# Attention, experts and a rational layer on one core: gates by slot, low parts of the output weight on VectorE

## The edit

Rows are stored without the gate. The gates go to a DRAM table of one word per token, are gathered by the same index as the rows, and ScalarE applies them to the gathered rows. The first expert's rows are not scaled; its output is multiplied by a row of gates instead, made by a matmul of ones with a diagonal. The low part of `w_out` is made by VectorE, in halves, and ScalarE makes both of the first two high parts ahead of the last expert. Some pieces of the first block change their slice. The last slice's sums and its VectorE work stand in another order.

```diff
-            if t <= NT - LAST:
-                e.activation(xt[t % 2][:, :], rows_bank(t)[:, :], ACT.Copy).then_inc(s_x, 1)
-                return
-            e.wait_ge(s_gt, 2 * t + 2)
...
-        def act_scale(t):
...
+            e.activation(xt[t % 2][:, :], rows_bank(t)[:, :], ACT.Copy).then_inc(s_x, 1)
+            if t >= NT - LAST:
+                e.activation(xtH[t - (NT - LAST)][:, :], rows_bank(t)[:, :], ACT.Copy).then_inc(s_xh, 1)
...
             dve_crowd()
             dve_first_half(2 * WC - 1)
+            for t in range(late, NT):
+                dve_gate(t)
...
+        def pool_gates(x, dst, s_gate):
+
+            e = nc.gpsimd
+            e.wait_ge(s_gd, 32)
+            for s, n in enumerate(ROWS):
+                c = x * ST + s
+                e.indirect_dma_start(dst[0:n, s:s + 1], None, gdram[:, :],
+                                     bass.IndirectOffsetOnAxis(ap=index[0:n, c:c + 1], axis=0)).then_inc(s_gate, 16)
+
+        def act_weigh(r, i, par):
+
+            e = nc.scalar
+            e.wait_ge(r.xd, (i * 2 + (par + 1)) * (NMAIN * 16))
+            e.wait_ge(r.gd, (i * 2 + par) * (NMAIN * 16))
+            for s, n in enumerate(ROWS):
+                e.activation(xd[0:n, s, :], xd[0:n, s, :], ACT.Copy, scale=gate_of[par][0:n, s:s + 1]).then_inc(r.xg, 1)
...
         def pe_x(r, i, par):
 
             e = nc.tensor
-            e.wait_ge(r.xd, (i * 2 + (par + 1)) * (NMAIN * 16))
+            e.wait_ge(r.xg, (i * 2 + par) * NMAIN)
...
+            if isinstance(i, int) and i + par == 0:
+                e.tensor_tensor(yt[b][:, :, :], down_pair[b][:, :, 0:W], yt[b][:, :, :], ALU.add).then_inc(s_scale0, 1)
+                e.wait_ge(s_scale0, b + 2)
+                e.tensor_tensor(xs[:, m:m + n, bass.ds(start, W)], yt[b][:, :, :],
+                                scale0[:, None, :].to_broadcast([P, 2, W]), ALU.mult).then_inc(r.ys, n)
+                return
...
-                for c in range(2, WC):
-                    act_hH(r, i, par, c)
+                act_hH(r, i, par, 2)
+                act_weigh(r, *following(i, par))
+                act_hH(r, i, par, 3)
...
-        def pool_wout_ready(r, c):
-
-            e = nc.gpsimd
+        def dve_wout_ready(r, c, part):
+
+            e = nc.vector
             e.wait_ge(r.woH, c + 1)
-            cols = slice(c * OQ, (c + 1) * OQ)
+            cols = slice(c * OQ + part * OQ // 2, c * OQ + (part + 1) * OQ // 2)
...
             act_hH(r, i, par, 2)
-            act_wout_ready(ready, 1)
             act_hH(r, i, par, 3)
             act_win_ready(ready, 0)
+            act_win_ready(ready, 1)
             act_yt(r, i, par, 0, 2)
-            act_win_ready(ready, 1)
...
             start = dve_start(r, i, par)
+            dve_win_ready(ready, 1)
             dve_y(r, i, par, 0, 2, start)
-            dve_win_ready(ready, 1)
...
+            for n in (LASTN - 2, LASTN - 1):
+                step(n, 2)
             e.wait_ge(s_g, LASTN + 1)
             for s in range(TB // 2):
                 step(LASTN, s).then_inc(s_m2, 1)
+            step(LASTN - 2, 3)
             e.wait_ge(s_g, LASTN + 2)
-            for s in range(TB // 2, TB):
-                for n in (LASTN - 2, LASTN - 1):
-                    step(n, s)
-                step(LASTN, s).then_inc(s_m2, 1)
+            step(LASTN, 2).then_inc(s_m2, 1)
+            step(LASTN - 1, 3)
+            step(LASTN, 3).then_inc(s_m2, 1)
...
-            if n in (5, 6):
-                dve_win_late(2, n - 5)
-            elif n in (9, 11):
-                dve_win_late(3, (n - 9) // 2)
+            if n in (4, 5):
+                dve_win_late(2, n - 4)
+            elif n in (7, 9):
+                dve_win_late(3, (n - 7) // 2)
+            elif n in (8, 10):
+                dve_wout_late(2, (n - 8) // 2)
+            elif n in (13, 15):
+                dve_wout_late(3, (n - 13) // 2)
...
-                if t >= 2:
-                    store_x(t - 2)
+                if t >= 1:
+                    store_x(t - 1)
...
             e.wait_ge(main.xd, 16 * NMAIN)
             store_x(NT - 1)
+            e.wait_ge(s_gt, 2 * NT)
+            e.dma_start(gdram[1:NTOK + 1, :].rearrange("(t p) o -> p (t o)", p=P), gate_all[:, :],
+                        allow_slow_non_contiguous=True).then_inc(s_gd, 16)
```

More of the change, by code:

```diff
@@ L61, in build_program @@
     LAST = 3
+    gdram = nc.dram_tensor("gdram", (NTOK + 1, 1), F32, kind="Internal").ap()
     table = nc.dram_tensor("table", (NTOK, 4), U32, kind="Internal").ap()
@@ L106, in build_program @@
         crowd = sb(ctx, "crowd", [P, 1], I32)
+        gate0 = sb(ctx, "gate0", [P, NMAIN])
+        gate_of = [sb(ctx, f"gate_of{i}", [P, NMAIN]) for i in range(2)]
         T0 = sb(ctx, "T0", [P, 2, KD * FE], F32R)
@@ L163, in build_program @@
         lg_all = sb(early, "lg_all", [P, NT, E])
-        ex = sb(early, "ex", [P, E])
+        ex = [sb(early, f"ex{i}", [P, E]) for i in range(2)]
+        spread = sb(early, "spread", [P, W])
+        scale0 = sb(early, "scale0", [P, W])
         hot_all = sb(early, "hot_all", [P, NT, E], BF16)
@@ L207, in build_program @@
         s_st, s_se, s_sz = (sem(n) for n in ("s_st", "s_se", "s_sz"))
-        s_y, s_xT, s_xp, s_x, s_xs = (sem(n) for n in ("s_y", "s_xT", "s_xp", "s_x", "s_xs"))
-        s_xh, s_xd = sem("s_xh"), sem("s_xd")
+        s_y, s_xT, s_xp, s_x = (sem(n) for n in ("s_y", "s_xT", "s_xp", "s_x"))
+        s_xh, s_gd, s_g0, s_spread, s_full, s_scale0 = (sem(n) for n in ("s_xh", "s_gd", "s_g0", "s_spread", "s_full", "s_scale0"))
         s_lg, s_lc, s_pick, s_hot, s_xl = (sem(n) for n in ("s_lg", "s_lc", "s_pick", "s_hot", "s_xl"))
@@ L350, in y_free @@
                 e.wait_ge(s_x, NT - LAST + 1)
+                e.wait_ge(s_xh, 1)
         def pe_query_state(t):
@@ L447, in pe_x_late @@
             e = nc.tensor
[L448 to L451, removed]
+            e.wait_ge(s_xl, i + 1)
             e.wait_ge(s_fit, 2 * i + 2)
@@ L621, in act_gate @@
             e.wait_ge(s_pick, 3 * t + 1)
-            wait(e, s_gs, t)
-            e.activation(ex[:, :], lg_all[:, t, :], ACT.Exp, scale=-1.0, bias=mx_all[:, t:t + 1]).then_inc(s_ex, 1)
+            wait(e, s_gs, t - 1)
+            e.activation(ex[t % 2][:, :], lg_all[:, t, :], ACT.Exp, scale=-1.0, bias=mx_all[:, t:t + 1]).then_inc(s_ex, 1)
         def dve_gate(t):
@@ L628, in dve_gate @@
             e.wait_ge(s_ex, t + 1)
-            e.tensor_reduce(gsum_all[:, t:t + 1], ex[:, :], AX.X, ALU.add).then_inc(s_gs, 1)
+            e.tensor_reduce(gsum_all[:, t:t + 1], ex[t % 2][:, :], AX.X, ALU.add).then_inc(s_gs, 1)
             e.wait_ge(s_gs, t + 1)
@@ L828, in act_tile @@
                 act_first_half(t - SPLIT_FROM)
-            if t >= 2:
-                act_scale(t - 2)
             if t >= 1:
@@ L858, in dve_last_tiles @@
                 dve_first_half(c)
-            dve_gate(late)
             dve_index0()
@@ L869, in dve_last_tiles @@
             dve_logits_apart(late + 2)
-            dve_gate(late + 1)
             dve_place(late + 1)
@@ L904, in __init__ @@
                 self.xd, self.xt, self.xH, self.xL = (sem(f"{tag}_{n}") for n in ("xd", "xt", "xH", "xL"))
+                self.gd, self.xg = sem(f"{tag}_gd"), sem(f"{tag}_xg")
                 self.mm1, self.hH, self.hL = (sem(f"{tag}_{n}") for n in ("mm1", "hH", "hL"))
@@ L961, in pool_x_gather, with dve_spread, pe_scale0, dve_scale0 @@
                                      bass.IndirectOffsetOnAxis(ap=index[0:n, c:c + 1], axis=0)).then_inc(r.xd, 16)
+        def pool_gates(x, dst, s_gate):
[11 more added lines that the diff above has]
+                e.activation(xd[0:n, s, :], xd[0:n, s, :], ACT.Copy, scale=gate_of[par][0:n, s:s + 1]).then_inc(r.xg, 1)
+        def dve_spread():
+            e = nc.vector
+            e.wait_ge(s_g0, 16 * NMAIN)
+            e.memset(causal, 1.0).then_inc(s_spread, 1)
+            for s, n in enumerate(ROWS):
+                a = s * P
+                e.tensor_scalar(spread[0:n, a:a + n], ident[0:n, 0:n], gate0[0:n, s:s + 1], None, ALU.mult).then_inc(s_spread, 1)
+        def pe_scale0():
+            e = nc.tensor
+            e.wait_ge(s_spread, 1 + NMAIN)
+            for s, n in enumerate(ROWS):
+                a = s * P
+                last = e.matmul(bank[6][:, a:a + n], causal[0:n, :], spread[0:n, a:a + n], start=True, stop=True)
+            last.then_inc(s_full, 1)
+        def dve_scale0():
+            e = nc.vector
+            e.wait_ge(s_full, 1)
+            e.tensor_copy(scale0[:, :], bank[6][:, 0:W]).then_inc(s_scale0, 1)
         def pool_low_rows(i):
@@ L966, in pool_low_rows @@
             t = NT - LAST + i
-            e.wait_ge(s_xs, t + 1)
+            e.wait_ge(s_x, t + 1)
             e.wait_ge(s_xh, i + 1)
             e.tensor_tensor(xtL[i][:, :], xt[t % 2][:, :], xtH[i][:, :].bitcast(F32), ALU.subtract).then_inc(s_xl, 1)
[L971 to L978, removed]
         def pool_x_stored():
```

(75 more changed lines are left out.)

17 lines of the change are left out of this document (1 added, 16 removed).

## The computation

```python
# stage one: decayed attention, B=2 H=8 S=768 D=64
state = gamma * state + einsum('bhd,bhe->bhde', k[:, :, t], v[:, :, t])
y[:, :, t] = scale * einsum('bhd,bhde->bhe', q[:, :, t], state)
# stage two: 1536 tokens of 512, 8 experts with 1024 hidden units, capacity 384
logits = x @ w_gate
expert_idx = argmax(logits, axis=1)
probs = exp(logits - max); probs /= probs.sum(-1) + 1e-09
gate_w = probs[arange(N), expert_idx]
h = maximum(einsum('ecd,edf->ecf', disp, w1), 0.0)
y = einsum('ecf,efd->ecd', h, w2)
out[i] = gate_w[i] * y[expert_idx[i], pos[i]]      # kept tokens only
# stage three: 2048 hidden units
h = x @ w_in
P = a[0] + a[1] * h + a[2] * h**2 + a[3] * h**3
Q = 1.0 + abs(b[0]) * abs(h) + abs(b[1]) * h**2
return (P / (Q + 1e-6)) @ w_out
```

## Where the time went without the edit

| what | value |
|---|---|
| median of 3 runs | 540.23 us (540.23 to 542.34) |
| the profiled execution | 541.07 us |
| its span | 539.3 us |
| PE busy | 511.8 us (95%) |
| VectorE (DVE) busy | 435.9 us (81%) |
| ScalarE (ACT) busy | 328.0 us (61%) |
| GpSimd (POOL) busy | 99.5 us (18%) |

### One profiled run, no edit

The page is one execution under the profiler, slowest core; times in us unless marked ns, Lnnn a source line. Parts: engine busy times, 40 slices in busy tenths (PEclk is TensorE's granted clock), DMA queues, the critical chain, the costliest instruction groups (busy, mean ns, idle before and its releaser), DMA issues. The chain is left out here.

```text
span 539.3 us, 9055 instructions
## 1 busy us (share of the span) xinstructions
PE 511.8 (95%) x3296; PEld 440.8 (82%) x3296; DVE 435.9 (81%) x823; ACT 328.0 (61%) x524; POOL 99.5 (18%) x99
## 2 busy tenths in 40 slices
PE   7998979999999999987999898999999999999994
PEld 6887869999999999977787676888888888888883
DVE  3678878896786876975699999988798988888793
ACT  2576746585575575754568584667565657565651
POOL 3533432383110110033000422003000002000002
PEclk9999999999999999988999999999999999999999
DMA  9999973997847649530400000002000001000001
GB/s 193 224 283 214 281 258 100 374 336 229 289 163 267 212 165 313 186 126 1 159 2 0 0 2 0 1 0 80 1 1 0 1 0 42 38 0 1 0 1 78
DMA packets 61004, 62.31 MB, mean 116 GB/s; under 512 B 41377, under 2 KB 41889, under 8 KB 60962
## 3 DMA queue, kind: packets, MB, share of 16 engines
q1 hardware_dynamic: 57346, 54.56, 33.0%
q0 software_dynamic: 2496, 6.84, 3.7%
q10 hardware_dynamic: 1120, 0.35, 0.3%
HBM read 55.43 MB, written 6.32 MB: 114 GB/s over the span
## 5 line engine op out<-in xcount | busy, mean ns | idle before, releaser
L951 DVE TENSOR_TENSOR T<-raw,T 128x1024 fp32r<-128x1024 f32 x60 | 73.9, 1261 | 24.8 <-ACT T L945 24.8
L945 ACT ACTIVATE T<-raw 128x1024 fp32r<-128x1024 f32 x60 | 60.5, 1068 | 27.9 <-PE yrows L1055 27.9
L1048 PE MATMUL up_low<-x2H,T 128*128 128x512 f32 x172 | 67.5, 393 | 4.5 <-DVE pa L1708 3.4
L1049 PE MATMUL up_low<-xsL,T 128*128 128x512 f32 x172 | 67.5, 392 | 0.0
L1050 PE MATMUL up_low<-x2H,T 128*128 128x512 f32 x172 | 66.9, 389 | 0.0
L1675 ACT ACTIVATE sq<-up_low 128x512 f32<-128x512 f32 x43 | 25.5, 593 | 58.4 <-PE up_low L1050 58.2
L1695 DVE SCALAR_TENSOR_TENSOR wa<-sq,coef,wa 128x512 f32<-128x512 f32 (+1 forms) x49 | 36.1, 736 | 27.3 <-ACT wa L1677 27.3
L1687 ACT ACTIVATE rc<-wa,cst 128x512 f32<-128x512 f32 (+1 forms) x49 | 35.1, 717 | 31.2 <-DVE wa L1695 28.5
L1769 POOL DMA_INDIRECT out_dram<-xs,rec x12 | 12.9, 1071 | 196.1 <-ACT xs L1757 192.7
L1054 PE MATMUL middle<-hHL,T 128*128 128x448 f32 x128 | 43.4, 393 | 3.1 <-DVE hHL L1127 3.1
L1048 PEld LDWEIGHTS up_low<-x2H,T 128*128 128x128 f32 x172 | 32.3, 188 | 13.4 <-issue 5.9
(11 more groups left out here) (216 smaller groups left out, 1343.7 us busy)
## 6 DMA issues: line engine op xcount, KB each, us to landing
raw<-in_moe_w_dram SPq DMA_DIRECT2D x14, 2048.0 KB, 9.7
raw<-in_moe_w_dram SPq DMA_DIRECT2D x8, 512.0 KB, 4.7
w_out_raw<-in_moe_w_out_dram SPq DMA_DIRECT2D x4, 1024.0 KB, 9.2
qin<-in_q_dram SPq DMA_DIRECT2D x12, 256.0 KB, 5.4
kin<-in_k_dram SPq DMA_DIRECT2D x12, 256.0 KB, 5.5
vin<-in_v_dram SPq DMA_DIRECT2D x12, 256.0 KB, 5.8
xbuf<-xt SPq DMA_DIRECT2D x12, 256.0 KB, 3.8
w_in_raw<-in_moe_w_in_dram SPq DMA_DIRECT2D x1, 2048.0 KB, 7.9
```

The costliest lines, as they stand in the source:

```text
L945: e.activation(WT[w][:, 0, cols], raws[par][:, w, cols], ACT.Copy).then_inc(r.wH[w], 1)
L951: e.tensor_tensor(WT[w][:, 1, cols], raws[par][:, w, cols], WT[w][:, 0, cols].bitcast(F32), ALU.subtract).then_inc(r.wL[w], 1)
L1048: nc.tensor.matmul(out_, aL, bH, start=start, stop=False)
L1049: nc.tensor.matmul(out_, aH, bL, start=False, stop=False)
```

## Expected

TensorE, busy 511.8 of 539.3 us, was taken as the bound, so only its waits pay. Gains of -7 us against a 6 us wait gave -1 us; with some more gain likely, 538.5 us, range 533.5 to 543.5.

## Measured

The edit cost 0.86% of the run time.

The changed kernel takes 545.62 us (544.88 to 545.9, four runs) against 540.47 us for the kernel before on the same chip: a ratio of 1.0086, 95% interval 1.006 to 1.0111. The profiled execution took 545.9 us, with a span of 544.1 us.

A forecast was written before the change was run, and what follows sets the result against it.

The forecast's parts named there:

- one new chain: Ahead of the second expert's transposes: gates stored, gathered and applied after the index; TensorE waits some 6 us, once.
- a little more gain: First block: some more gain likely where GpSimd (Pool) no longer disturbs VectorE; no size given.
- index cast to the gates' store: Gate chain, first part: VectorE ends the gates about 3 us after the index cast.
- store to landing: Gate chain: storing 1536 single words may need some 7 us, set beside a query load's 1024 packets in 5.4 us.
- both gathers and landing: Gate chain: two gathers and their landing cost about 4.5 us, judged by the earlier row gathers.
- scaling, to the transposes: Gate chain, last part: scaling the gathered rows costs 1 us; rows ready about 15.5 us after the cast.
- Moving the low parts of `w_out` from GpSimd to VectorE: First block: eight more subtractions on nearly full VectorE, but Pool's competing work goes; counted as +0.5 us.
- Moving the ScalarE copy (`woH`): Last expert's hidden low parts: a weight copy between two evictions, wait 3.1 us; moving it gives about 2 us.
- Stage one: Without scaling there, about 2.5 us back: the 2.2 us low-row wait at its end and a little ScalarE delay.
- The earlier second subtraction for `w_in`: Doing the second w_in subtraction earlier gives about 1 us.
- The alternated last sums: Last sums: nine matmuls no longer stand behind the last gL, which gives about 2 us.
- The strongest way to slower: Word-wise store takes 10 us or more behind weight loads and VectorE limits the first block: about 545 us.

## Afterwards

### Why the prediction of 538.5 us was wrong

The prediction was -7 us of gains and +6 us for one new chain, the gates' way through DRAM to the gathered rows: -1 us in sum, and 538.5 us with a little more gain where GpSimd no longer disturbs VectorE; its range was 533.5 to 543.5 us. The measured time is 545.62 us, 0.9% slower than before.

**Main cause.** The gates of all tokens are stored as 1536 single words and must be gathered and applied before the second expert's rows are transposed. TensorE waits 12.8 us there, once, and its clock falls to 1.2 GHz meanwhile, which costs about 1.7 us more. With the gates stored in 128 runs of 48 bytes (the index was left as it is, so rows get other tokens' gates) and the first two experts leaving their gates out and not waiting for them, the kernel took 530.76 us, a ratio of 0.9802 to the kernel before, against 1.0086 with the chain: the chain is worth 0.0284 of 540.5 us, 15.3 us (12 to 19 us by the two intervals).

**The step that failed: the size of the new chain.** It was named as the one thing against the change and put where it is, but its price was 6 us and it measured 12.8 us. By terms:

| term | predicted, us | measured, us |
|---|---|---|
| index cast to the gates' store | 3 | 2.3 |
| store to landing | 7 | 10.2 |
| both gathers and landing | 4.5 | 8.4 |
| scaling, to the transposes | 1 | 1.4 |
| sum | 15.5 | 22.3 |

The store was priced by the packets of a 256 KB query load, 1024 in 5.4 us. By their count alone 1536 would take 8.1 us (an estimate, 5.4 x 1536 / 1024), so the 7 us were below the prediction's own rule, and that load's packets are 256 bytes long and go the other way. Single words written to DRAM took 10.2 us here and 12.6 us in another run; with runs of 48 bytes the same 6 KB landed in 3.2 us. The Trainium skill, "DMA: Bandwidth & Descriptors", section "Why small descriptors are slow (HBM only)", says that small descriptors pay fixed costs per packet and per DMA operation; both layouts are small, and the runs here agree in that the one with a twelfth of the pieces lands in a third of the time. That these costs are what fills the 10.2 us, no run shows.

The gathers were priced by the row gathers before. From the start of the first issue to landing those took up to 5.4 us (85.44 to 90.87), not 4.5, and they landed 2.3 us after their last issue. The prediction overlooked what leaves together with the gate gathers. The weight load waits for the rows. The rows landed late beside the single words: 9.3 us after their issue in the changed kernel, and 9.9 us with the first two experts not waiting for their gates. So the load left at 98.33 us instead of 90.87, in the same instant as the gate gather. With the loads held until the gates were in, the gates landed 1.7 us after their gathers instead of 6.2 us. With runs of 48 bytes and held loads together the wait was 1.8 us and the kernel took 534.51 us, a ratio of 0.9883.

**The clock was left out.** No term stood for what an idle TensorE costs after the wait. The granted clock was 0.50 from 99 to 111 us, and the transposes took 1.76 us instead of 0.93.

**The gains were larger than said, and partly for another reason.** The prediction had 7 us. With the gate chain out of the way the rest measured -2% (0.974 to 0.9864), about 10.7 us of 541.78. Behind the second expert's transposes the two traces give -3.65 us up to the blocks and -7.55 us in the blocks.

- Moving the low parts of `w_out` from GpSimd to VectorE was counted as 0.5 us of loss. This was the wrong sign. With it alone undone the blocks took 6.1 us longer (270.64 against 264.58 us). The kernel as a whole then took 559.71 us, a ratio of 1.0376 against 1.0086, but that is more than the move is worth: the two large subtractions of GpSimd ran one behind the other in the last experts there, and did not in the kernel before. In the first block of the kernel before, GpSimd's subtractions made VectorE's work longer than VectorE's own versions do. These are two of VectorE's groups between 295 and 328 us (us busy, mean ns), and a part of the timelines there:

```profile
L1735 DVE SCALAR_TENSOR_TENSOR zero<-pa,ab,zero 128x512 f32<-128x512 f32 x5 | 8.0, 1595 | 0.0
L1742 DVE TENSOR_TENSOR gL<-zero,rc 128x512 fp32r<-128x512 f32 x5 | 6.4, 1285 | 0.0
```

```profile
295.52 6.80 POOL L1475 TENSOR_TENSOR woL<-w_out_raw,woH 128x1024 fp32r<-128x1024 f32 x2 [45.75 <-ACT woH L1468]
...
296.60 0.67 DVE L1702 TENSOR_TENSOR pa<-pa,sq 128x512 f32<-128x512 f32 x1
297.20 2.88 DVE L1735 SCALAR_TENSOR_TENSOR zero<-pa,ab,zero 128x512 f32<-128x512 f32 x1
300.00 0.74 DVE L1708 SCALAR_TENSOR_TENSOR pa<-middle,ab,pa 128x512 f32<-128x512 f32 x1
300.67 2.21 DVE L1742 TENSOR_TENSOR gL<-zero,rc 128x512 fp32r<-128x512 f32 x1
```

  Over the whole kernel the two operations take 746 and 680 ns in the median. So the two groups cost 7.3 us more than they should (5 x 0.85 and 5 x 0.61), on an engine that was busy for all of the 33 us; VectorE's own four subtractions in the first block of the changed kernel take 1.24 us each, 5.0 us. The Trainium skill, "GPSIMD Engine Reference", section "Specifications", says that GpSimd's SBUF interfaces are shared with VectorE, in contention with instructions that have two SBUF inputs. The trace agrees in part: all that was stretched has two inputs in SBUF, and `pa` with an input in PSUM (`middle`) kept its 0.74 us, but three operations with two SBUF inputs that ran beside the first 1.7 us of the recorded subtraction also kept their time (the `pa` at 296.60 us is one).
- Moving the ScalarE copy (`woH`) away from between two evictions of the last expert was to give 2 us. It moved, and TensorE's wait for the hidden layer's low parts (`hHL`) went from 3.1 to 0.6 us, that for VectorE's sum ahead of them (`hs`) from 2.0 to 0.8 us. But the timelines of the kernel before show that the 3.1 us were not spent behind this copy:

```profile
243.21 1.92 ACT L1455 ACTIVATE woH<-w_out_raw 128x2048 fp32r<-128x2048 f32 x1
245.20 4.57 POOL L1462 TENSOR_TENSOR woL<-w_out_raw,woH 128x2048 fp32r<-128x2048 f32 x1 [10.13 <-ACT woH L1455]
245.34 0.54 ACT L1114 ACTIVATE hs<-up_high 128x448 f32<-128x448 f32 x1 [0.22 <-PE up_high L1055]
...
247.08 3.17 DVE L1127 SCALAR_TENSOR_TENSOR hHL<-hs,hHL 128x448 fp32r<-128x448 f32 x1
...
250.30 0.74 PE L1054 MATMUL middle<-hHL,T 128*128 128x448 f32 x1 [3.10 <-DVE hHL L1127]
```

  The copy was over at 245.13 us, and the eviction behind it still waited for TensorE. VectorE's `hHL` then took 3.17 us instead of 0.63, beside GpSimd's subtraction. The wait for `hs` reads alike: in front of it a VectorE subtraction of 1.22 us took 3.65 us (from 232.50 us) beside GpSimd's from 230.46 us. The copy counts only in that it releases GpSimd's subtraction. In the kernel with the copies at their new place and the low parts still on GpSimd, the wait for `hHL` was 0.6 us, but that for `hs` 5.7 us. So this gain, too, comes from the low parts that left GpSimd, and the step that blamed the copy was wrong. With the two waits, the lower clock behind them is gone as well (0.51 from 250 to 252 us before, 1.00 from 250 to 350 us in the changed kernel).
- Stage one was said to give 2.5 us. The 2.2 us for the low rows went, but 2.5 us for the stored rows' gather came in its place (0.2 us before), and the waits for key loads grew from 0.3 to 3.4 us in the profiled execution. The index cast came at 85.78 us there, later than the 84.40 us of before, and at 82.9 to 84.6 us (83.9 in the mean) in six other runs with the same stage one. That is about 0.5 us earlier than before, not 2.5 us.
- The earlier second subtraction for `w_in` was to give 1 us. TensorE's wait at the first products of the blocks was 1.1 us before, 0.6 us in the changed kernel and 0.8 to 1.0 us in six other runs with the same order, so half of that at most is seen.
- The alternated last sums (the last slices' sums in another order) were to give 2 us. TensorE's two waits of 0.90 and 0.75 us in the last sums are gone, but the tail from the last matmul to the end grew by 1.5 us. The four output stores are now issued one behind the other, as the timelines of GpSimd show: first the last issue of the kernel before, then the last two of the changed one.

```profile
534.64 0.97 POOL L1769 DMA_INDIRECT out_dram<-xs,rec  x1 [1.16 <-DVE xs L1762]
```

```profile
536.95 0.97 POOL L1807 DMA_INDIRECT out_dram<-xs,rec  x1 [0.30 <-issue]
538.23 0.97 POOL L1807 DMA_INDIRECT out_dram<-xs,rec  x1 [0.30 <-issue]
```

  In the one the last issue waited for its sum, in the other only for the issue ahead of it. That makes 0.3 us of the 1.5 (1.70 instead of 1.40 us after the start of the last matmul). The other 1.2 us is the last store itself: the span ended 5.9 us after the start of its issue instead of 4.7 us, in all seven runs with this order. Why it lands later is open. So this part was about even, and no run had the last sums alone changed.

**The strongest way to slower** named 545 us for two things together, and only one came true. The word store took 10 us or more, though not behind weight loads: they left after it. VectorE did not become the limit in the first block; TensorE's waits from 250 to 340 us fell from 10.1 to 3.7 us (3.4 + 3.1 + 2.5 + 1.1 against 1.0 + 0.8 + 0.7 + 0.6 + 0.6). That the time came out near 545 us is thus partly luck. In the blocks, the move from GpSimd gives 6.1 us by the one run and the last sums' two waits 1.65 us, which together are about the 7.55 us; what the new order of the pieces gives by itself, no run took apart.

### What to carry to other kernels

A value that is tiny in bytes can be the longest transfer on a critical path: price a store by the number and the length of its contiguous pieces, and lay the table out so that each partition writes one run (the index that reads it has to follow). When a transfer chain is put on the path, write down what else is released by the same events, since a gather of a few hundred words that left together with megabytes of loads landed three to four times as late as without them. And an elementwise operation on GpSimd is not free when VectorE is full or TensorE waits for VectorE: compare its cost in VectorE's stretched operations with what VectorE itself would need, and before you blame the engine in front of a wait, look whether its work or the next engine's took longer than usual.

### What the runs showed of the hardware beyond expectation

- 1536 words of 4 bytes from SBUF to DRAM took 10.2 us to land in the profiled execution of the changed kernel, and 12.6 us in the run with the weight loads held; 128 runs of 48 bytes with the same content took 3.2 us. Row gathers of 448 KB in flight beside the single words landed 9.3 and 9.9 us after their issue instead of 2.3 us. In the changed kernel the DMA share was 0.78 and 0.93 from 88 to 92 us, at 139 and 74 GB/s, and at most 0.16 in the stretches measured from 93 to 99 us.
- The gathers of the gates, 224 words in two issues, landed 1.5 to 1.7 us after the second issue with the weight loads held, and 5.7 to 6.2 us after it with weight loads of 2 MB each in flight.
- Beside GpSimd subtractions of two SBUF operands, single VectorE operations of 1.22 us took 3.08, 3.65 and 4.99 us, and one of 0.63 us took 3.17 us, while others beside them were not touched. In these and in the first block's cases the stretched operation ended 0.5 to 1.1 us after the end of a GpSimd subtraction, which looks more like waiting for it to end than like running slowly beside it; no run tests that.
